# One more duo of decays loaded behind the second duo's last y, its keys behind the fourth duo's lanes, in a one-core scan and two feed-forward layers

**Profiler page.** How to read it: one execution, slowest core, us unless ns; L and a number is a source line. 1 busy time by engine, 2 the same in 40 slices (tenths; PEclk the granted TensorE clock), 3 DMA queues, 4 the chain that set the end, 5 groups by cost and what they waited for, 6 DMA issues and landing times.

```text
span 1529.9 us, 37351 instructions
## 1 busy us (share of the span) xinstructions
PE 1393.9 (91%) x16320; PEld 1199.3 (78%) x16320; DVE 778.5 (51%) x1137; ACT 486.7 (32%) x861; POOL 410.0 (27%) x787
## 2 busy tenths in 40 slices
PE   3177769999899989999989999999999999999999
PEld 2177657777777777777767899899899999899898
DVE  7836637677576686654566533333333333333333
ACT  1032334544445454455555312121111212121111
POOL 0516248446455474560020201010010101010000
PEclk9997689989989999999999999999999999999999
DMA  5544653945736657453454301001010101000012
GB/s 143 133 92 115 152 116 92 205 105 150 174 105 179 137 137 185 98 150 78 135 161 123 100 32 38 1 1 38 1 39 0 39 1 38 1 1 1 1 48 56
DMA packets 169349, 130.04 MB, mean 85 GB/s; under 512 B 118884, under 2 KB 141924, under 8 KB 168164
## 3 DMA queue, kind: packets, MB, share of 16 engines
q1 hardware_dynamic: 137380, 92.93, 24.5%
q10 hardware_dynamic: 31808, 34.74, 8.5%
HBM read 107.19 MB, written 20.45 MB: 83 GB/s over the span
## 4 chain that ended last, share of the span: by engine, by line
PE 69%; DVE 12%; DMA 6%; issue 4%; POOL 4%; ACT 2%; SPq 2%; DVEq 0%; ACTq 0%; POOLq 0%
PE bank L750 30%; PE bank L758 21%; PE bank L790 5%; DVE CI L856 2%; POOL LU L1294 2%; POOL PROD L1292 2%; PE bank L794 2%; PE bank L582 1%; DVE KBT L867 1%; DMA LN<-blocks_scratch 1%; DVE CT L847 1%; PE bank L722 1%; PE bank L569 1%; DMA XZ<-turned_scratch 1%; PE bank L687 1%
## 5 line engine op out<-in xcount | busy, mean ns | idle before, releaser
L758 PE MATMUL bank<-UC,HH 128*128 128x320 f32 x1536 | 345.6, 309 | 0.2 <-DVE X L1040 0.2
L1248 ACT ACTIVATE HH<-bank 128x512 fp32r<-128x512 f32 x192 | 114.4, 598 | 524.7 <-PE bank L750 524.7
L750 PE MATMUL bank<-XC_hi,UC 128*128 128x512 f32 x768 | 270.4, 392 | 0.9 <-DVE HL L1065 0.9
L1065 DVE SCALAR_TENSOR_TENSOR HL<-bank,HH 128x512 fp32r<-128x512 f32 x192 | 132.1, 691 | 253.9 <-ACT HH L1248 253.8
L758 PEld LDWEIGHTS bank<-UC,HH 128*128 128x128 f32 x1536 | 258.6, 188 | 2.6 <-DVE X L1040 0.7
L758 PE MATMUL bank<-UC,HL 128*128 128x320 f32 x768 | 236.9, 308 | 0.0
L1312 POOL TENSOR_TENSOR UC<-RAWC,UC 128x352 fp32r<-128x352 f32 x64 | 62.6, 1015 | 637.0 <-ACT UC L1216 637.0
L1044 DVE SCALAR_TENSOR_TENSOR X<-bank,P,X 128x320 f32<-128x320 f32 x168 | 92.5, 551 | 171.5 <-PE bank L758 171.5
L750 PEld LDWEIGHTS bank<-XC_hi,UC 128*128 128x128 f32 x768 | 144.1, 188 | 32.2 <-DVE HL L1065 1.1
L1294 POOL TENSOR_TENSOR LU<-LU,PROD 128x30 f32<-128x30 f32 (+4 forms) x330 | 160.2, 486 | 25.9
L1292 POOL TENSOR_TENSOR PROD<-LN,LU 128x30 f32<-128x30 f32 (+4 forms) x330 | 155.2, 470 | 25.9
(11 more groups left out here) (112 smaller groups left out, 2594.9 us busy)
## 6 DMA issues: line engine op xcount, KB each, us to landing
U1R<-in_wb ACTq DMA_DIRECT2D x46, 384.0 KB, 3.5
U2R<-in_wb ACTq DMA_DIRECT2D x46, 320.0 KB, 3.6
RAWC<-in_wc SPq DMA_DIRECT2D x8, 1408.0 KB, 6.4
KBT<-in_kb SPq DMA_DIRECT2D x24, 416.0 KB
RV<-in_rv SPq DMA_DIRECT2D x12, 832.0 KB
VU<-in_vn SPq DMA_DIRECT2D x12, 640.0 KB
LN<-blocks_scratch SPq DMA_DIRECT2D x24, 256.0 KB, 5.8
CT<-in_w SPq DMA_DIRECT2D x24, 211.2 KB
```

Of the source, the lines that this page charges most:

```text
L750: t = pe.matmul(bank[i][:, :], lhs, rhs, start=n == 0, stop=n == len(pairs) - 1)
L758: t = pe.matmul(bank[i][:, 0:DM], g[:, f, cols], wt, start=f == 0 and n == 0, stop=f == n_f - 1 and n == 2)
L1065: dve.scalar_tensor_tensor(out=HL[step % 2][:, f, :], in0=bank[i][:, :], scalar=0.0, in1=HH[step % 2][:, f, :].bitcast(F32), op0=ALU.max, ...
L1248: act.activation(HH[step % 2][:, f, :], bank[i][:, :], ACT.Relu).then_inc(hh_c, 1)
```

**Starting point.**

| what | value |
|---|---|
| time, median of 3 | 1530.18 us (1527.09 to 1531.66) |
| the profiled execution: its own time | 1531.71 us |
| the profiled execution: its span | 1529.9 us |
| mean granted TensorE clock over the span | 0.964 |
| TensorE busy, share of the span | 91% |
| VectorE, ScalarE, GpSimd busy | 51%, 32%, 27% |
| TensorE busy, 170 to 180 us / 180 to 210 us | 6.12 of 10 us / 28.57 of 30 us |
| TensorE busy, 210 to 230 us | 7.10 of 20 us |
| granted clock, 200 to 210 / 210 to 220 / 220 to 230 us | 1.00 / 0.80 / 0.50 |

**Computes.**

```python
for t in range(S):
    y[:, :, t] = einsum('bhd,bhde->bhe', r[t], state)
    Sa = einsum('bhde,bhe->bhd', state, a[t])
    state = state * w[t] - einsum('bhd,bhe->bhde', Sa, b[t]) + einsum('bhd,bhe->bhde', v[t], k[t])
x = y as (3072, 320)
x = (relu(x @ w_in) ** 2) @ w_out
p = domain_probs / domain_probs.sum(-1)
out = sum over e of p[:, e] * (relu(x @ w1[e]) @ w2[e])
```

**Change tried.** In `begin`, the two `load_decays(4, x)` (four DMA issues on SyncE's queue: decays `CT` and `AT` for both parts) move from behind `save_blocks(3)` to behind `store_y(1, 1)`. The two `load_keys(4, x)` move from ahead of `lanes(3)` to behind it. The instructions and the data are the same; only SyncE issues these loads, so only its queue has another order.

```diff
                 reciprocal(3, 1, 1)
                 output(1, 1)
                 store_y(1, 1)
+                for x in range(2):
+                    load_decays(4, x)
                 scale(3, 1)
                 corner_first(2)
                 turn_kb(3, 1)
                 load_x(0)
                 corner_last(2)
                 bring_first(2)
                 scores(3, 1)
                 save_blocks(3)
+                lanes(3)
                 for x in range(2):
-                    load_decays(4, x)
                     load_keys(4, x)
-                lanes(3)
                 own(3)
                 for part in range(2):
                     invert(3, part)
```

**After the run.** Change in run time: -0.61%.

| | before | after |
|---|---|---|
| time, median | 1530.36 us (4 executions, 1527.09 to 1531.66) | 1520.46 us (4 executions, 1519.0 to 1522.34) |
| ratio, 95% interval | | 0.9939 (0.9919 to 0.9960) |
| profiled execution: its time, its span | 1531.71, 1529.9 us | 1521.63, 1519.8 us |
| mean granted TensorE clock | 0.964 | 0.972 |

The changed kernel is faster by 9.9 us by the medians of this measurement (9.3 us by the ratio, which is not the quotient of the medians). In a second one, with 12 executions of it beside 23 of the kernel before, it is faster by 6.4 us by the medians and by 4.1 us by the ratio (the fifth experiment). Source lines behind the edit are one higher than before.

The account below looks back on a forecast made before the run. Transfers and GpSimd work, not TensorE, were taken to bound the prologue's end. GpSimd starting about 5.5 us earlier, less half a microsecond for a busy VectorE, gave a gain of 5.0 us: 1525.2 us, range 1520.5 to 1530.5.

Parts of the forecast that it names:

- the lanes are issued half a microsecond earlier: End of the prologue, SyncE's queue: the fourth duo's lanes go near 166.5 instead of 167.01, when the blocks have landed.
- The lanes' transfer, forecast at 6 to 7 us: Fourth duo's lanes, no decays or keys ahead: landing takes 6 to 7 us, not 11.24; GpSimd starts about 5.5 us earlier.
- GpSimd slowed by a busy VectorE, forecast at 0.5 us: Fourth duo's inversion: GpSimd shares more of its time with a busy VectorE, which takes half a microsecond off the gain.
- the rest of the gain passes one for one to XZ: After GpSimd's inversion: the remaining gain of 5.0 us passes to the XZ transfer and to the kernel's end.
- the end of TensorE's own work near 210 us: End of the prologue: TensorE's own work of that stage is done near 210 us; it then waits for XZ.
- VectorE's wait of 6.61 us for the fifth duo's decays: VectorE's first scan of the fifth duo no longer idles 6.61 us; no gain, as the scaling then waits for keys.
- the forecast had it a microsecond later: VectorE's wait for keys landing at about 173 moves TensorE's stage by about a microsecond, inside the wait after 210.
- The way to a slower kernel: Keys land at 180 or later, moving TensorE's stretch from 180 to 210 by 8 us: about 1536 us; chance of slower 0.10.

Follow-up runs that it names:

- the fifth experiment: The changed kernel, unaltered, timed again in 12 executions beside 23 of the kernel before: median 1523.26 us, ratio 0.9973.
- keys alone: Against the kernel before, only the fifth duo's keys move behind the fourth duo's lanes; its decays stay ahead: median 1525.56 us, ratio 0.9987.
- decays alone: Against the changed kernel, the fifth duo's keys go back ahead of the fourth duo's lanes; its decays stay early: median 1526.60 us, ratio 0.9975.

**Why the prediction was right in direction, and what is open of its size.**

The forecast was 1525.2 us, a gain of 5.0, with a range of 1520.5 to 1530.5. The measured median is 1520.46 us, at the lower end of the range (0.04 us under it), beside 1530.36 us of the kernel before. A second measurement, with 12 executions of the changed kernel and 23 of the kernel before, gave 1523.26 us beside 1529.64 us: a gain of 6.4 us by the medians and of 4.1 by the ratio. The 95% intervals are gains of 6.1 to 12.4 us (ratios 0.9919 to 0.9960) and of 0.6 to 7.8 us (0.9949 to 0.9996). They have 6.1 to 7.8 us in common. The forecast gain lies in the second interval and below the first, so the times alone do not show that it was too small. The terms behind it can be judged one by one, and several were off, partly against each other.

**The main cause.** The fourth duo's lanes, the triangular blocks that GpSimd inverts, had stood in the DMA queues behind 1670 KB of loads for the fifth duo. With those out of the way the transfer took 4.25 us instead of 11.24. GpSimd's inversion, which waited for nothing else, started and ended earlier: it ended 43.5 us after the start of the blocks' store to DRAM, where it had ended after 49.4. TensorE had stood 12.9 us waiting for its result and now stood 3.4 us (8.3 in a second trace). Two runs show that this chain sets the time. With both loads put behind the lanes instead, so that VectorE waited 10.24 us for the decays instead of 6.61, the kernel was still faster than before (ratio 0.9960, 0.9939 to 0.9980). With GpSimd's inversion held back until it ended where it had ended before the change, 49.0 us behind the store of the blocks against 49.4, the gain was gone (ratio 1.0012, 0.9989 to 1.0035). Across the variants the gain by the ratio goes with how much sooner the inversion ended: 2.0 us where it ended 2.1 us sooner (keys alone), 3.8 where 5.1 (decays alone), 4.1 where 5.3 (the whole change again), 6.1 where 6.0 (both loads behind the lanes) and a loss of 1.8 where 0.4 (GpSimd held back). Each is one trace, and each gain is good to 3 us or so.

**The forecast that the lanes are issued half a microsecond earlier.** This was about right: counted from the start of the store of the blocks they were issued 0.8 us sooner (0.7 in the second trace).

**The lanes' transfer, forecast at 6 to 7 us.** It was mis-sized: it took 4.25 and 4.29 us in two traces of the changed kernel. With only the fifth duo's keys ahead, their issue begun 3.0 us before that of the lanes, it took 5.93 us; with only its decays ahead, begun 1.8 us before, 7.58 us. The keys and the r and v loads, which are issued right behind the lanes, cost them little. The Trainium skill ("DMA: Bandwidth & Descriptors", on queues, rings and completion order) says that each DMA engine consumes a ring's descriptors in order. The four durations agree: 4.25 us with none of these loads ahead, 5.93 and 7.58 us with half of them, 11.24 us with all.

**GpSimd slowed by a busy VectorE, forecast at 0.5 us.** This was mis-sized the other way. The inversion grew from 31.7 us to 33.6 and 34.1 us in the two traces, so the loss was about 2 us. That VectorE is its cause is not shown. VectorE was busy for 20.9 us of the inversion before and for 23.1 and 23.6 us after, but with both loads behind the lanes for 27.2 us, and the inversion took 34.2 us there, hardly more.

**The forecast that the rest of the gain passes one for one to XZ, the inverses as TensorE loads them, and to the end.** This step missed a term. The wait of TensorE was also a fall of its clock: the work from the first matmuls on XZ (the corner matmuls) to VectorE's next scan took 13.3 us before and 11.1 and 10.7 us in two traces of the changed kernel. That is about 2.4 us less, on top of the shorter wait. When GpSimd was held back, 13.4 us were back too. The forecast also put the end of TensorE's own work near 210 us. Its last matmul before the wait ended at 213.0, so the wait was 12.9 us long, which changes nothing in its sum.

Set together, counted from the store of the blocks to that scan: the issue 0.8 us and the transfer 7.0 us sooner, the inversion 1.9 us longer (2.4 in the second trace), the round trip 1.3 us shorter in the first trace and 1.5 us longer in the second, and the clock 2.2 and 2.6 us. With the unrounded terms that gives 9.5 us for the first trace (78.1 to 68.6 us) and 6.5 for the second (78.1 to 71.6). The round trip, through DRAM from the end of the inversion to the first corner work, took 14.1 and 16.9 us in two executions of one kernel and 15.4 before, so its part is not shown to be an effect of the change. Another 2.4 us of the first pair's distance in time lay ahead of the second duo's last y store, before the change can act.

**VectorE's wait of 6.61 us for the fifth duo's decays, whose end was forecast to be worth nothing.** This held. It turned into a wait of 8.66 us for the keys (7.51 in the second trace). Counted from the store of the blocks, VectorE's state update came 2.1 us later in the first trace of the changed kernel and 0.8 us later in the second, where the forecast had it a microsecond later. With VectorE made 5.3 us longer in that stage, the ratio was that of the changed kernel (0.9971 and 0.9973 on one chip, each give or take 0.002).

**The way to a slower kernel: the fifth duo's keys land at 180 or later and hold up VectorE and, behind it, TensorE.** It did not come about. The keys landed 6.9 us after their issue, at 171.5 (5.7 us in the second trace), although lanes, r and v were in flight.

What stays open is the exact size. Single executions of one kernel spread over 10 to 19 us where ten or more were taken. A lead at the scan is not the gain at the end either: the traced execution with both loads behind the lanes was 10.1 us ahead of the kernel before at that scan and 1.3 us ahead at its end. From that scan to the end the eight traced executions took 1287.8 to 1299.5 us, and what makes this differ stays open. The two halves of the change alone, the decays early (ratio 0.9975) and the keys late (0.9987), cannot be told from each other or from the whole. The decays' early load and the keys' later one take traffic from ahead of the same transfer, and their shares were not settled.

**What to carry to other kernels.**

Look in the queue's timeline for what stands ahead of the transfer that an idle engine is waiting for. Loads whose buffers are free earlier belong earlier, and those needed later belong behind it. A wait that vanishes from one engine's timeline may be worth nothing, as here VectorE's did. Delaying the engine that is thought to bind, by a repeated instruction, tests that in one run, if it is executed often enough: here single executions of one kernel spread over 10 us and more. When the wait that shrinks is TensorE's, look at its granted clock behind the wait too.

**What the runs showed of the hardware.**

A TensorE wait cost more than its length. After waits of 12.9 and 11.6 us (the kernel before, and GpSimd held back) the clock was at 0.50 for some ten microseconds of work, and the stretch from the corner matmuls to VectorE's next scan took 13.3 and 13.4 us. It took 11.1 and 10.7 us in the two traces of the changed kernel, after waits of 3.4 and 8.3 us, so it did not follow the length of the wait step by step. It took 9.8 us (218.6 to 228.38) where the wait was 0.8 us and the clock stayed at 1.00.

Ten copies of 64x512 on GpSimd, 0.61 us each by the median of the trace, took 9.16 us in place of 6.1 where VectorE was busy for 6.78 us of that time and the DMA share was 0.88. Which of the two slows them is not shown.

The same transfer of XZ (two issues, 64 KB each) took from 6.5 to 9.6 us in the chains of the traced kernels. The two traces of the changed kernel have 7.29 and 7.90, so some of this is spread between executions.
